# The last block's result copied and stored by token tile instead of as a whole

**Profiler page.** How to read it: one execution, slowest core, us unless ns; L and a number is a source line. 1 busy time by engine, 2 the same in 40 slices (tenths; PEclk the granted TensorE clock), 3 DMA queues, 4 the chain that set the end, 5 groups by cost and what they waited for, 6 DMA issues and landing times.

```text
span 793.1 us, 11547 instructions
## 1 busy us (share of the span) xinstructions
PE 745.3 (94%) x4410; PEld 656.1 (83%) x4410; DVE 477.2 (60%) x823; ACT 310.1 (39%) x648; POOL 184.1 (23%) x187
## 2 busy tenths in 40 slices
PE   2556999999999999999999999999999999999997
PEld 2545999999998888888888888888888888888886
DVE  6345888878978786888688754934242432434222
ACT  4354455455356444644554245431211212121211
POOL 4277533334524332434233200000000000000000
PEclk9757999999999999999999999999999999999999
DMA  7961232223223221231110053030110202000000
GB/s 203 259 215 61 78 102 72 101 75 105 69 81 105 88 79 58 87 105 61 42 54 1 1 182 120 1 110 4 36 39 0 74 1 74 0 34 1 34 0 34
DMA packets 40057, 56.37 MB, mean 71 GB/s; under 512 B 3457, under 2 KB 29058, under 8 KB 39618
## 3 DMA queue, kind: packets, MB, share of 16 engines
q1 hardware_dynamic: 39570, 54.57, 22.3%
q10 hardware_dynamic: 432, 1.06, 0.4%
HBM read 47.65 MB, written 7.96 MB: 70 GB/s over the span
## 4 chain that ended last, share of the span: by engine, by line
PE 83%; DVE 7%; POOL 3%; DMA 2%; SPq 2%; issue 1%; ACT 1%; ACTq 0%; DVEq 0%; POOLq 0%
PE bank L663 25%; PE bank L627 20%; PE bank L641 5%; PE bank L643 5%; PE bank L642 5%; PE bank L553 4%; PE bank L677 3%; PE bank L679 3%; PE bank L678 3%; PE bank L645 3%; PE bank L646 2%; PE bank L561 1%; PE bank L568 1%; POOL wproj L369 1%; PE bank L590 1%
## 5 line engine op out<-in xcount | busy, mean ns | idle before, releaser
L627 PE MATMUL bank<-x_split,w_hi 128*128 128x512 f32 (+2 forms) x560 | 170.7, 372 | 2.2 <-ACT x_split L759 2.2
L627 PE MATMUL bank<-x_split,w_lo 128*128 128x512 f32 (+2 forms) x336 | 121.9, 365 | 0.0
L627 PEld LDWEIGHTS bank<-x_split,w_hi 128*128 128x128 f32 x560 | 103.9, 191 | 16.2 <-ACT x_split L759 2.6
L795 ACT ACTIVATE g_full<-bank 128x512 f32<-128x512 f32 (+2 forms) x112 | 59.8, 534 | 143.7 <-PE bank L627 142.0
L993 DVE SCALAR_TENSOR_TENSOR g_full<-g_full,beta,bank 128x512 f32<-128x512 f32 (+2 forms) x112 | 74.7, 667 | 38.4 <-ACT g_full L795 37.5
L641 PE MATMUL bank<-g_hi,wproj 128*128 128x512 f32 (+2 forms) x224 | 84.9, 379 | 3.5 <-DVE g_lo L974 3.5
L1014 DVE TENSOR_TENSOR best<-bank,first_of_max 128x512 f32<-128x512 f32 x36 | 24.9, 692 | 103.9 <-PE bank L663 77.4
L804 ACT ACTIVATE g_hi<-g_full 128x512 fp32r<-128x512 f32 (+2 forms) x112 | 63.2, 564 | 61.4 <-DVE g_full L993 61.3
L974 DVE TENSOR_TENSOR g_lo<-g_full,g_hi 128x512 fp32r<-128x512 f32 (+2 forms) x112 | 70.3, 627 | 18.9 <-ACT g_hi L804 18.1
L643 PE MATMUL bank<-g_hi,wproj 128*128 128x512 f32 (+2 forms) x224 | 81.5, 364 | 0.0
L642 PE MATMUL bank<-g_lo,wproj 128*128 128x512 f32 (+2 forms) x224 | 81.4, 363 | 0.0
(11 more groups left out here) (115 smaller groups left out, 1399.6 us busy)
## 6 DMA issues: line engine op xcount, KB each, us to landing
u_bcast<-u_scratch SPq DMA_DIRECT2D x24, 512.0 KB, 4.4
kv<-in_kv SPq DMA_DIRECT2D x24, 324.0 KB, 3.0
out<-final SPq DMA_DIRECT2D x6, 640.0 KB, 3.8
q_t<-in_q_t SPq DMA_DIRECT2D x24, 120.0 KB
k_t<-in_k_t SPq DMA_DIRECT2D x48, 60.0 KB
wproj_raw<-in_w_out SPq DMA_DIRECT2D x4, 640.0 KB, 10.5
o_gate<-in_o_gate SPq DMA_DIRECT2D x4, 640.0 KB, 4.8
w_raw<-in_w_max SPq DMA_DIRECT2D x2, 1152.0 KB, 6.5
```

Source lines behind the costliest of these rows:

```text
L627: ins = pe.matmul(ps[:, 0:cols], w[:, a, f], xs[:, x, 0:cols], start=(m == 0), stop=(m == 7))
L795: act.activation(gf[:, n % GF_SLOTS, 0:cols], hid[j % HID_BANKS][:, 0:cols], ACT.Relu, scale=-1.0).then_inc(neg_done, 1)
```

**Starting point.**

| what | value |
|---|---|
| time, median of 3 runs | 793.49 us |
| profiled execution, own time | 794.83 us |
| profiled execution, span of the trace | 793.1 us |
| TensorE busy | 745.3 us, 94% |
| VectorE busy | 477.2 us, 60% |
| ScalarE busy | 310.1 us, 39% |
| mean granted TensorE clock | 0.975 of full speed |
| chain that ended last | PE 83%, DVE 7%, POOL 3%, DMA 2%, SPq 2% |

**Task.**

```python
x = attention(q, k, v, i_gate, f_gate, o_gate)         # gated linear attention, rows for B * S = 3072 tokens
h = x @ w_in                                           # layer 1: 320 -> 2048
g = np.maximum(h, 0.0) + alpha * np.minimum(h, 0.0)
x = g @ w_out                                          # 2048 -> 320
# layer 2, at the end of which the change acts
h = np.maximum(np.maximum(x @ w1, x @ w2), x @ w3)     # 3072 x 320 -> 3072 x 768
out = h @ w_out                                        # 3072 x 768 -> 3072 x 320, float32
```

**Modification.** For the last block alone, TensorE signals each token tile's last product (`tile2_out`). ScalarE copies tiles 0 and 2, VectorE tiles 1 and 3, each copy with a semaphore of its own, and SyncE issues one store of 128 rows (160 KB) for each tile. The other five blocks are as before. The last wait counts the additional transfers.

```diff
+        tile2_out = sem("last_tile2_out")
+        tile_ready = [sem(f"last_tile_ready{t}") for t in range(TT2)]
...
-                store_out(p, b2)
+                if b2 + 1 < NBLK2:
+                    store_out(p, b2)
+            for t in range(TT2):
+                rows_at = (NBLK2 - 1) * T2 + t * 128
+                sp.wait_ge(tile_ready[t], 1)
+                sp.dma_start(out[rows_at:rows_at + 128, :], final[:, (NBLK2 - 1) % 2, t, :]
+                             ).then_inc(out_stored[(NBLK2 - 1) % 2], 16)
             for p in range(2):
-                sp.wait_ge(out_stored[p], 16 * (NBLK2 // 2))
+                blocks = (NBLK2 + 1 - p) // 2
+                sp.wait_ge(out_stored[p], 16 * (blocks + (TT2 - 1 if p == (NBLK2 - 1) % 2 else 0)))
...
+                last = b2 + 1 == NBLK2 and f + 1 == J2
                 for t in range(TT2):
...
                     ins = pe.matmul(o, lo, wo_h[:, f, :], start=False, stop=(f == J2 - 1))
-                ins.then_inc(proj2_out, 1)
+                    if last:
+                        ins.then_inc(tile2_out, 1)
+                if not last:
+                    ins.then_inc(proj2_out, 1)
...
+            def last_tile(t):
+                act.wait_ge(tile2_out, t + 1)
+                act.activation(final[:, (NBLK2 - 1) % 2, t, :], acc2[t][:, 0:DM], ACT.Copy).then_inc(tile_ready[t], 1)
...
-                final2(b2)
+                if b2 + 1 < NBLK2:
+                    final2(b2)
+            act.wait_ge(out_stored[(NBLK2 - 1) % 2], 16 * ((NBLK2 - 1) // 2))
+            for t in range(0, TT2, 2):
+                last_tile(t)
...
+            dve.wait_ge(out_stored[(NBLK2 - 1) % 2], 16 * ((NBLK2 - 1) // 2))
+            for t in range(1, TT2, 2):
+                dve.wait_ge(tile2_out, t + 1)
+                dve.tensor_copy(final[:, (NBLK2 - 1) % 2, t, :], acc2[t][:, 0:DM]).then_inc(tile_ready[t], 1)
```

**Predicted.** The prediction took a serial tail of 5.1 us behind the last product as the place to gain: 793.5 - 0.9 (earlier issue) - 1.1 (shorter landing) = 791.5 us, range 790.8 to 792.5.

**Outcome.** Run time stayed within half a per cent, down by 0.33%.

The kernel after takes 791.44 us, the median of 7 runs (790.82 to 791.93), against 793.92 us for the kernel before on the same chip (793.32 to 794.3, 7 runs). The ratio is 0.9967, 95% interval 0.9956 to 0.9978: 2.6 us faster, between 1.7 and 3.5. The profiled execution took 791.61 us, its span is 789.9 us. The same kernel measured again, on another occasion beside the kernel before, gave a ratio of 0.998 (0.9968 to 0.9991), 1.6 us, between 0.7 and 2.5.

The account below looks back on a forecast made before the run.

Parts of the forecast that it names:

- serial tail: Behind TensorE's last product: wait, copy, issue, move and signal follow one another without overlap, 5.1 us.
- The earlier issue: Last block's end: only tile 3's copy stays on the path, last store issued about 788.5 instead of 789.42, 0.9 us gained.
- Less behind the last issue: Last store's transfer: only a quarter of the bytes remains, landing 2.0 us against about 3.2, 1.1 us gained.
- The additions: Last block's three issues, four waits and some semaphores: hidden, but for perhaps 0.05 us.
- The other side: Last block's four transfers run one behind the other, 2.1 us each: about 796.3 us; chance of slower 0.03.
- The gain from the earlier issue alone: Last block's store: only the earlier issue counts, landing stays 3.2 us: 792.6 us, within 0.2%; chance of same 0.22.

**Why the prediction was right: the end was a serial tail, and both of its halves were overlapped.**

**The main cause.** Behind the last product nothing overlapped: wait, four copies, one issue, 640 KB, landing. Signals by tile put three of the four copies beside the products, so the last issue comes 0.86 us earlier. Stores by tile let the bytes of the first tiles flow while the last tile is copied, issued and still without bytes of its own, so that what follows the last issue is 1.29 us shorter. From the last maximum on VectorE, a fixed point just ahead of the change's place, to the end of the program (the tail) the kernel needed 9.33 us before and 7.17 us after, in both profiles of it. These 2.16 us are the change's effect. The measured times, 2.6 us (1.7 to 3.5) and in a second measurement 1.6 us (0.7 to 2.5) less, lie on both sides of it.

**How near it came.** The forecast was 793.5 - 0.9 - 1.1 = 791.5 us, and 791.44 us was measured. The gain of 2.0 us was right within 0.2 us, which the tails show. That the two times agree within 0.1 us is luck: the same kernel took 791.07 us on another occasion, and the kernel before, which the forecast took at 793.5 us, took 793.92 and 793.26 us beside them.

**The earlier issue, forecast 0.9 us.** Right. The last issue moved from 5.65 to 4.79 us behind the last maximum. With the copies by tile but a single store, the tail was 8.47 us, so this part alone brings 0.86 us.

**Less behind the last issue, forecast 1.1 us.** Right in kind, a little small: from the last issue to the end it is 2.38 us instead of 3.67, 1.29 us less. A 160 KB store landed 1.9 us after its issue where I had allowed at least 2.0. The picture behind it was partly wrong. The prediction let the first three tiles' bytes flow before the last issue, with a quarter left behind it. In the trace only a quarter had flowed by then (170 of 655 thousand bytes), since the first bytes come 0.9 us behind the first issue. Nearly half flowed in the 0.9 us between the last issue and the time at which a lone store's bytes would start, and so cost almost nothing: with the other three stores left out, the end came 0.13 us earlier behind the last issue. Two stores of 320 KB landed in 2.3 to 2.4 us, and with the last issue at the same place the tail was 7.62 us, 0.45 us longer. For this the Trainium skill (DMA: Bandwidth & Descriptors, "Anatomy of one DMA — SWDGE (gpsimd) path") gives about 2.0 us plus bytes at 436 GB/s, for transfers issued by GpSimd; by that the step from 640 to 160 KB would be worth an estimated 1.1 us. These stores, issued by SyncE, moved at 307 to 368 GB/s, and the step from 3.2 to 1.9 us is 1.3 us; the estimate of 2.4 us for 160 KB by the same formula is above the 1.8 to 1.9 us measured here.

**The parts and their sum.** Stores by tile without signals by tile gave a tail of 8.47 us, 0.86 us less than before. The two parts alone sum to 1.72 us and together bring 2.16. The missing 0.44 us is the price of four issues where the copies leave no room for them. Behind the last product the four copies came every 0.32 us and the issues only every 0.45 us, so the last issue was 0.43 us later than the single one before, and the 1.29 us behind it came down to 0.86. With signals by tile a copy comes about every 0.44 us, and the last issue starts 0.10 us behind its copy.

**The additions, forecast hidden.** Nearly: the last issue starts 0.10 us after its tile is ready, where a single 160 KB store's started after 0.03 us, and behind the earlier tiles' bytes the last store needs 0.13 us more. With only the last tile stored, the tail was 6.97 us against 7.17.

**The other side, transfers worked off one behind the other at their full 2.1 us.** It did not come about. Issues 0.39 to 0.51 us apart each landed in 1.8 to 1.9 us, and the DMA engines moved the four as one stretch of 2.0 us. Most of a 160 KB store's landing time is latency, and these latencies overlapped.

**The gain from the earlier issue alone, 0.9 us.** It was the other case named, and with one store it is what came: a tail of 8.47 us. With four stores the tail is 1.30 us shorter than that.

**The part that needn't be there.** ScalarE alone, copying each tile when it is signalled, gave a tail of 7.17 us, the same as with both engines. A copy (0.44 us) is as short as a tile's products (0.44 us), so the alternation with VectorE (0.49 us a copy) is worth nothing here.

**What the forecast did not see.** It took the kernel's time as fixed ahead of the change. Two profiles of the kernel after had their last maximum at 782.71 and at 780.38 us. Other versions had it anywhere from 780.9 to 783.2, and the kernel before, profiled once, at 783.77. From the first finished block (at 570.2, 569.1 and 566.8 us in three profiles) to the last maximum all need the same 213.6 us, and from 80 us on TensorE is busy for 698.2 us of 700 in each. So nearly all of the scatter, 3.1 of the 3.4 us between the earliest and the latest, is made in the first 80 us, in which the granted clock falls as low as 0.50 of full speed (TensorE at 1.2 GHz instead of 2.4; from 40 to 50 us in each of the three profiles). Whether the clock makes the scatter or only goes with it isn't shown. It can't come from a change at the end of the program as far as its work goes; that a different program starts slightly differently isn't excluded, but 35 runs of the kernel before, without any change, themselves went from 790.97 to 794.57 us. The difference between the two measurements, 2.6 and 1.6 us, is of that size.

**What goes further.** Doing the last slice's maximum and its split in two halves of 256 tokens removes TensorE's stall between the last two slices' products. The tail falls to 6.50 us (two profiles: 6.49 and 6.50), 2.8 us under the kernel before, and the times were 790.4 us and 790.13 us (ratios 0.9958 and 0.9968); beside the second, the change alone took 791.07 us. Those two times differ by 0.9 us, but their intervals overlap, so this step rests on the tails. With ScalarE's own queue for the last tile in addition the tail was 6.47 us and the time 790.24 us, no different in time.

**What to carry to other kernels.**

At the end of a program, follow the last product to the last byte: whatever is copied and stored as a whole there can be signalled, copied and stored in pieces whose size makes copy, issue and bytes take about the same time as the products of one piece. Here stores in one, two and four pieces were tried, and four was best by the tail; finer pieces weren't tried. What remains is the last piece's copy, its issue and its landing. If the copies come faster than the issues, as they did here behind a single signal (0.32 against 0.45 us), the issues take back part of the gain. A second engine for the copies brought nothing here, where one copy took no longer than one piece's products. For changes worth 0.3%, measure from a fixed instruction near the change to the end of the span, since the start of the program may scatter by more than the gain.

**What the runs showed of the hardware.**

- 160 KB land 1.8 to 1.9 us after their issue by SyncE, 320 KB 2.3 to 2.4, 640 KB 3.2. That is about 0.5 us for each 160 KB, so by estimate some 1.3 us of these landings don't depend on the size; for 160 KB this is the larger part. Stores issued 0.39 to 0.51 us apart overlapped in this latency: the last of four ended the span 2.38 us after its issue, a lone one 2.25 us.
- SyncE issues stores that are ready every 0.39 to 0.50 us, and the next issue starts 0.04 us behind the end of the one before.
- A wait costs TensorE more than the idle time printed beside it. With 0.42 us in brackets, the next but one matmul started 0.68 us later than at the usual 0.15 us from start to start, and taking the wait away shortened the tail by 0.68 us. The idle time is counted from a modelled end, and the first two matmuls behind the wait start 0.25 us apart where neighbours start 0.15 us apart.
- A VectorE operation of 128x256 takes 0.42 us where one of 128x512 takes 0.69, and two of them in a row take 0.76 us. So halving this chain of three operations brought its first half forward (ready 1.4 us instead of 2.1 us behind the start of the maximum) at hardly any cost.
